# A fused attention and two-MLP kernel: the score stage gets more buffers, its loops are written out, and eight matrix products are put ahead of it

## The chip, the cores and the metric

The kernel runs on one core of one Trainium2 chip. The metric is the device time of one execution in microseconds (us); lower is better. Three executions of the kernel before took 1205.88, 1205.89 and 1206.69 us, with a median of 1205.89 us.

The core has five instruction streams that run side by side and meet at semaphores: TensorE (PE; its weight loads are shown apart as PEld), VectorE (DVE), ScalarE (ACT), GpSimd (POOL) and SyncE (SP). SP does no arithmetic here; it issues all the transfers between HBM and on-chip memory, which 16 DMA engines carry out.

## The reference

For N = 6016 tokens of C = 256 channels, in float32:

```python
qn = q / (norm(q, axis=tokens) + 1e-6)      # every channel is normed over the tokens
kn = k / (norm(k, axis=tokens) + 1e-6)
s  = kn.T @ qn / tau                        # 256 x 256: the score, a sum over all tokens
a  = softmax(s, axis=-1)
x  = v @ a
h  = x @ w_in                               # 256 -> 2048
x2 = (h * clip(h + 3, 0, 6) / 6) @ w_out    # 2048 -> 256 (called w_mid in the kernel)
y  = (silu(x2 @ w_gate) * (x2 @ w_val)) @ w_out2   # 256 -> 1536 -> 256
```

The score is a sum over all 6016 tokens, so nothing behind the softmax can begin before all of q and k has been read.

## The kernel before

Each float32 operand is cut in two parts, a rounded one ("hi") and what is left of it ("lo"), both in a type that TensorE takes at full rate. A product is then three products: hi by hi, hi by lo and lo by hi.

**The stages.** First the score stage: q and k come in by chunks of tokens, are cut in parts, and TensorE sums the score over the tokens. Then a short softmax of 256 x 256. Then `win` (the weight w_in) is multiplied with the softmax, which gives `eff`, so that v goes straight to the hidden layer. Then 12 blocks of tokens run through both MLPs. The block loop takes by far most of the time, and TensorE sets its pace.

**The score stage in detail.** Each of the 128 partitions holds 47 tokens (`TPP`). They are read in 14 chunks of 1, 2, 2, 4, then eight of 4, then 4 and 2 tokens for each partition. I call them chunk 0 to chunk 13. For each chunk:

- SP (lines 256 to 272) issues the load of k and that of q, into `k_raw[c % 2]` and `q_raw[c % 2]`. From chunk 2 on it first waits until the chunk two places back has been cut (`chunk_cut`) and squared (`squared`). With each of the eight looped chunks it also loads one 512-column piece of `win`.
- ACT (function `chunk`, lines 368 to 380) rounds k into the hi half of `k_parts` (line 372), rounds q into the hi half of `q_parts` (line 375), and squares q into `q_sq` (line 379). Ahead of line 372 it waits for k and, from chunk 2 on, for `chunk_used` of the chunk two places back: TensorE must have read those parts. With a looped chunk it also rounds the piece of `win` (line 385).
- DVE (lines 505 to 519) subtracts to get the lo half of k (line 507) and of q (line 510, which raises `chunk_cut`), and adds the squares to `sq_sums` (line 518).
- PE (lines 701 to 727) waits for `chunk_cut` and runs, for each token of a partition and each half `m` of the channels, three products: lines 715, 719 and 724. I call these three a group; there are 47 x 2 = 94 groups. The last product of a chunk raises `chunk_used`.

There are two buffers each for `q_raw`, `k_raw`, `q_parts` and `k_parts`, and one `q_sq`. The eight looped chunks are a loop of four rounds of two chunks on ACT, DVE and PE; the others are written out.

**Behind the score stage.** SP issues, in this order and as soon as it gets there: four pieces of w_mid, the first block of v, the two halves of w_gate (into `gate_raw`), and the two halves of w_val (into `val_raw`). Then DVE and ACT do the softmax; PE transposes it and runs `keep_busy` products on `ident` in its pauses (line 747). DVE rounds the halves of gate and val (line 611) between the pieces of `eff`, and POOL subtracts to get the lo parts of the weights.

Every wait is on a semaphore, and each engine runs its own list in order. Nothing waits on a clock time.

Of the kernel before, what the change touches and what calls it, by code (L numbers as in the profile page):

```python
# [30 lines left out]
P = 128  # L31


def attention_mlp_mlp(nc, q, k, v, tau, w_in, w_mid, w_gate, w_val, w_out, out):
# [17 lines left out]
    assert sum(chunk_tokens) == TPP and LOOPED % 2 == 0 and len(FIRST) % 2 == 0  # L52
    PAIRS = (len(FIRST) // 2, (len(FIRST) + LOOPED) // 2)
# [51 lines left out]
    with ctx:  # L105
# [15 lines left out]
        gate_hi, gate_lo, gate_raw = cut_pair("gate", [P, CT, F2])  # L121
        val_hi, val_lo, val_raw = cut_pair("val", [P, CT, F2])
# [26 lines left out]
        q_raw = [sb(f"q_raw{n}", [P, CH, C], F32, early) for n in range(2)]  # L149
        k_raw = [sb(f"k_raw{n}", [P, CH, C], F32, early) for n in range(2)]  # L150
        q_parts = [sb(f"q_parts{n}", [P, CH, 2, C], F32R, early) for n in range(2)]
        k_parts = [sb(f"k_parts{n}", [P, CH, 2, C], F32R, early) for n in range(2)]
        q_sq = sb("q_sq", [P, CH, C], F32, early)
# [4 lines left out]
        x2_hi, x2_lo = (sb(n, [P, CT, BLOCK], F32R) for n in ("x2_hi", "x2_lo"))  # L158
        y_nat = sb("y_nat", [P, BLOCK // SQ, GC])
# [15 lines left out]
        q_loaded = [sem(f"q_loaded{n}") for n in range(2)]  # L175
        k_loaded = [sem(f"k_loaded{n}") for n in range(2)]
        win_loaded = [sem(f"win_loaded{n}") for n in range(2)]
# [74 lines left out]
        def _(sp):  # L252
# [3 lines left out]
            for c, n in enumerate(chunk_tokens):  # L256
                if c >= 2:
                    sp.wait_ge(chunk_cut, c - 1)
                    sp.wait_ge(squared, c - 1)
                sp.dma_start(k_raw[c % 2][:, 0:n, :], k_v[:, t0:t0 + n, :])\  # L260
                    .then_inc(k_loaded[c % 2], 16)
                sp.dma_start(q_raw[c % 2][:, 0:n, :], q_v[:, t0:t0 + n, :])\
                    .then_inc(q_loaded[c % 2], 16)
                t0 += n
                piece = c - len(FIRST)
                if 0 <= piece < IN_PIECES:
                    if piece >= 2:
                        sp.wait_ge(win_hi_ready, piece - 1)
# [3 lines left out]
                        .then_inc(win_loaded[c % 2], 16)  # L272
# [94 lines left out]
        def _(act):  # L367
            def chunk(c, b, n, peeled=False):
                act.wait_ge(k_loaded[b], 8 * (c - b) + 16)
                if not peeled:  # L370
                    act.wait_ge(chunk_used, c - 1)
# [5 lines left out]
                if not (peeled and b == 0):  # L377
                    act.wait_ge(sums_updated, c)
# [531 lines left out]
```

## Time and profile before

| what | value |
|---|---|
| median of three runs | 1205.89 us (1205.88 to 1206.69) |
| the profiled execution: span of its instructions | 1204.4 us |
| PE busy | 1188.8 us, 99% of the span |
| DVE, ACT, POOL busy | 579.0, 499.1, 63.1 us |
| first product of the score on PE | 5.44 us |
| first product of the softmax's tail on PE (line 739) | 65.76 us |
| bytes moved | 33.80 MB, of them 256 to 275 GB/s in the first 60 us |

The span runs from the first to the last instruction of the profiled execution; the run time of 1205.89 us also holds some 1.5 us that lie around it. In the rows below a time is in us from the start of the span. A row of a timeline gives the start, the length, the engine, the line, the operation, and the names and shapes of what is written and read; in brackets stands how long the engine sat idle before it and what it had waited for. PE's products overlap in its pipeline, so the pace is read from the distance between two starts, not from the length.

### The profile page before, as it was taken

How to read it: one execution, taken by the hardware profiler on the slowest of the kernel's cores; microseconds unless marked ns; L12 is line 12 of the kernel's file. 1: busy time of each engine (PE TensorE's matmuls, PEld its weight loads, DVE VectorE, ACT ScalarE, POOL GpSimd, SP SyncE). 2: the span in 40 equal slices, each digit the busy share in tenths (PEclk: the TensorE clock that was granted, in tenths of full speed). 3: DMA queues.
4: the chain of work that ended last, by engine and by line, in shares of the span. 5: the costliest groups of instructions: out<-in, count | busy, mean ns of one | idle time of the engine just before them, and what ended most of it. 6: DMA issues, size and time to landing. Idle time of an engine off the chain costs nothing.

```text
span 1204.4 us, 14574 instructions
## 1 busy us (share of the span) xinstructions
PE 1188.8 (99%) x5270; PEld 985.6 (82%) x5270; DVE 579.0 (48%) x846; ACT 499.1 (41%) x818; POOL 63.1 (5%) x51
## 2 busy tenths in 40 slices
PE   7999999999999999999999999999999999999998
PEld 6887888888888888888888888888888888888998
DVE  6787535535534534534543543543553553453443
ACT  6764424424424434433433442442442442343342
POOL 2359000000000000000000000000000000000000
PEclk9999999999999999999999999999999999999999
DMA  7760001001001000000000000100100100000000
GB/s 256 275 211 18 1 1 35 0 0 35 0 0 27 8 0 17 17 0 17 17 0 16 19 0 0 35 0 0 35 0 0 30 0 0 18 1 1 18 1 14
DMA packets 59250, 33.80 MB, mean 28 GB/s; under 512 B 50528, under 2 KB 54368, under 8 KB 59232
## 3 DMA queue, kind: packets, MB, share of 16 engines
q1 hardware_dynamic: 59232, 33.56, 9.5%
q8 instruction: 11, 0.18, 0.1%
q14 instruction: 7, 0.06, 0.0%
HBM read 27.39 MB, written 6.16 MB: 28 GB/s over the span
## 4 chain that ended last, share of the span: by engine, by line
PE 95%; DVE 2%; ACT 1%; issue 1%; DMA 0%; SPq 0%; DVEq 0%; ACTq 0%
PE ps L795 53%; PE ps L829 37%; PE ps L715 2%; PE ps L719 2%; PE ps L724 1%; DVE act_full L642 0%; ACT act_hi L466 0%; DVE eff_lo L619 0%; DVE val_hi L611 0%; DMA k_raw<-in_k 0%; DVE act_lo L631 0%; DVE v_t L584 0%; DVE k_parts L507 0%; ACT mid_hi L444 0%; ACT eff_hi L439 0%
## 5 line engine op out<-in xcount | busy, mean ns | idle before, releaser
L466 ACT ACTIVATE act_hi<-act_full 128x512 fp32r<-128x512 f32 (+1 forms) x336 | 209.4, 623 | 375.7 <-DVE act_full L651 211.9
L631 DVE TENSOR_TENSOR act_lo<-act_full,act_hi 128x512 fp32r<-128x512 f32 (+1 forms) x336 | 235.8, 702 | 233.2 <-ACT act_hi L466 233.2
L651 DVE TENSOR_TENSOR act_full<-factor,ps 128x512 f32<-128x512 f32 (+1 forms) x144 | 97.5, 677 | 241.5 <-PE ps L795 240.7
L642 DVE SCALAR_TENSOR_TENSOR act_full<-factor,ps 128x512 f32<-128x512 f32 (+1 forms) x192 | 128.9, 671 | 111.1 <-ACT factor L452 109.6
L452 ACT ACTIVATE factor<-ps 128x512 f32<-128x512 f32 (+1 forms) x192 | 112.9, 588 | 130.5 <-PE ps L795 130.5
L829 PE MATMUL ps<-act_hi,mid_hi 128*128 128x512 f32 (+1 forms) x384 | 151.5, 395 | 2.3 <-DVE act_lo L631 2.2
L829 PE MATMUL ps<-act_hi,mid_lo 128*128 128x512 f32 (+1 forms) x384 | 149.4, 389 | 0.0
L795 PE MATMUL ps<-vt_hi,eff_lo 128*128 128x512 f32 (+1 forms) x384 | 148.8, 388 | 0.0
L795 PE MATMUL ps<-vt_hi,eff_hi 128*128 128x512 f32 (+1 forms) x384 | 148.5, 387 | 0.0
L458 ACT ACTIVATE factor<-ps 128x512 f32<-128x512 f32 (+1 forms) x144 | 84.7, 588 | 151.4 <-PE ps L795 150.6
L829 PE MATMUL ps<-act_lo,mid_hi 128*128 128x512 f32 (+1 forms) x384 | 147.2, 388 | 0.0
L795 PE MATMUL ps<-vt_lo,eff_hi 128*128 128x512 f32 (+1 forms) x384 | 145.8, 385 | 0.0
L795 PE MATMUL ps<-x_hi,gate_hi 128*128 128x512 f32 (+1 forms) x288 | 112.9, 392 | 0.7 <-ACT x_hi L483 0.7
L795 PE MATMUL ps<-x_lo,val_hi 128*128 128x512 f32 (+1 forms) x288 | 112.8, 392 | 0.0
L795 PE MATMUL ps<-x_hi,val_lo 128*128 128x512 f32 (+1 forms) x288 | 112.3, 390 | 0.0
L795 PE MATMUL ps<-x_hi,val_hi 128*128 128x512 f32 (+1 forms) x288 | 112.2, 390 | 0.0
L795 PE MATMUL ps<-x_hi,gate_lo 128*128 128x512 f32 (+1 forms) x288 | 112.2, 389 | 0.0
L829 PE MATMUL ps<-act_hi,wout_hi 128*128 128x512 f32 (+1 forms) x288 | 112.1, 389 | 0.0
L829 PE MATMUL ps<-act_hi,wout_lo 128*128 128x512 f32 (+1 forms) x288 | 111.9, 389 | 0.0
L795 PE MATMUL ps<-x_lo,gate_hi 128*128 128x512 f32 (+1 forms) x288 | 110.3, 390 | 0.0
L829 PE MATMUL ps<-act_lo,wout_hi 128*128 128x512 f32 (+1 forms) x288 | 110.1, 389 | 0.0
L829 PEld LDWEIGHTS ps<-act_hi,mid_hi 128*128 128x128 f32 x384 | 72.1, 188 | 19.4 <-DVE act_lo L631 5.0
(93 smaller groups left out, 1348.1 us busy)
## 6 DMA issues: line engine op xcount, KB each, us to landing
v_nat<-in_v SPq DMA_DIRECT2D x44, 128.0 KB, 2.7
out<-y_nat SPq DMA_DIRECT2D x44, 128.0 KB, 2.1
k_raw<-in_k SPq DMA_DIRECT2D x10, 512.0 KB, 3.9
q_raw<-in_q SPq DMA_DIRECT2D x10, 512.0 KB, 4.8
win_raw<-in_moe_w_in SPq DMA_DIRECT2D x8, 256.0 KB, 5.0
mid_raw<-in_moe_w_out SPq DMA_DIRECT2D x4, 512.0 KB, 7.1
gate_raw<-in_moe_w_gate SPq DMA_DIRECT2D x2, 768.0 KB, 6.1
val_raw<-in_moe_w_val SPq DMA_DIRECT2D x2, 768.0 KB, 8.6
```

The source lines that it names most:

```text
L452: nc.scalar.activation(factor[:, 0:w], H[bank_of(b)][:, 0:w], ACT.Relu, scale=1.0 / 6.0, bias=0.5).then_inc(factor_ready, 1)
L458: nc.scalar.activation(factor[:, 0:w], H[bank_of(b)][:, 0:w], ACT.Silu)\
L466: nc.scalar.activation(act_hi[:, slot, 0:w], act_full[t % 2][:, 0:w], ACT.Copy)\
L631: nc.vector.tensor_tensor(act_lo[:, slot, 0:w], act_full[t % 2][:, 0:w], act_hi[:, slot, 0:w].bitcast(F32), ALU.subtract)\
L642: nc.vector.scalar_tensor_tensor(act_full[t % 2][:, 0:w], factor[:, 0:w], 1.0, H[bank_of(b)][:, 0:w], ALU.min, ALU.mult)\
L651: nc.vector.tensor_tensor(act_full[t % 2][:, 0:w], factor[:, 0:w], H[bank_of(b + 1)][:, 0:w], ALU.mult)\
L715: nc.tensor.matmul(S[m][:, :], hi, q_parts[b][:, t, :, :], start=begin, stop=end, skip_group_check=True)
L719: nc.tensor.matmul(GRAM[:, C * m:C * (m + 1)], hi, k_parts[b][:, t, :, :].rearrange("p h (c t) -> p t h c", t=CT)[:, m], start=begin and m ...
L724: last = nc.tensor.matmul(S[m][:, C:2 * C], lo, q_parts[b][:, t, 0, :], start=False, stop=end, skip_group_check=True)
L795: last = nc.tensor.matmul(o, w[:, m, cols], x[:, m, 0:n_tok], start=n == 0, stop=n == len(parts) - 1)
L829: last = nc.tensor.matmul(o[m][:, 0:n_tok], cols(w[:, j, :], m), a[:, slot, 0:n_tok], start=first and m not in begun, stop=final and x >= 4)
```

## The change

It does five things, all in the score stage or its memory:

1. `q_raw` and `k_raw` get four buffers each, `q_parts` and `k_parts` three each, and `q_sq` two. The waits go with it: SP's load of chunk c waits for chunk c-4 instead of c-2, ACT's rounding of k for PE's use of chunk c-3 instead of c-2, and ACT's square for the sum of chunk c-2 instead of c-1.
2. The room comes from `gate` and `val`, which no longer have memory of their own but lie over the score stage's buffers. So SP waits for the last chunk to be cut and squared ahead of the loads of gate, and for PE's use of the last chunk ahead of the loads of val.
3. Each piece of `win` has a semaphore of its own, and its load no longer waits for the rounding of a piece two places back.
4. The loops of the score stage on ACT, DVE and PE are written out.
5. PE runs eight products of `ones` by `ones` ahead of chunk 0, as soon as POOL has written `ones`.

```diff
+    RAWS = 4
+    PARTS = 3
+    SQUARES = 2
+    WARM = 8
...
         mid_hi, mid_lo, mid_raw = cut_pair("mid", [P, FT1, C])
-        gate_hi, gate_lo, gate_raw = cut_pair("gate", [P, CT, F2])
-        val_hi, val_lo, val_raw = cut_pair("val", [P, CT, F2])
...
         early = ExitStack()
         win_hi, win_lo, win_raw = cut_pair("win", [P, CT * F1], early)
-        q_raw = [sb(f"q_raw{n}", [P, CH, C], F32, early) for n in range(2)]
+        q_raw = [sb(f"q_raw{n}", [P, CH, C], F32, early) for n in range(RAWS)]
...
-        q_parts = [sb(f"q_parts{n}", [P, CH, 2, C], F32R, early) for n in range(2)]
+        q_parts = [sb(f"q_parts{n}", [P, CH, 2, C], F32R, early) for n in range(PARTS)]
...
-        q_sq = sb("q_sq", [P, CH, C], F32, early)
+        q_sq = [sb(f"q_sq{n}", [P, CH, C], F32, early) for n in range(SQUARES)]
         sq_sums = sb("sq_sums", [P, CH, C], F32, early)
         early.close()
         wout_hi, wout_lo, wout_raw = cut_pair("wout", [P, FT2, C])
 
         x2_hi, x2_lo = (sb(n, [P, CT, BLOCK], F32R) for n in ("x2_hi", "x2_lo"))
+        gate_hi, gate_lo, gate_raw = cut_pair("gate", [P, CT, F2])
+        val_hi, val_lo, val_raw = cut_pair("val", [P, CT, F2])
...
             for c, n in enumerate(chunk_tokens):
-                if c >= 2:
-                    sp.wait_ge(chunk_cut, c - 1)
-                    sp.wait_ge(squared, c - 1)
...
+                slot = c % RAWS
+                if c >= RAWS:
+                    sp.wait_ge(chunk_cut, c - RAWS + 1)
+                    sp.wait_ge(squared, c - RAWS + 1)
...
                 piece = c - len(FIRST)
                 if 0 <= piece < IN_PIECES:
-                    if piece >= 2:
-                        sp.wait_ge(win_hi_ready, piece - 1)
...
             load_v(v_b[0])
+            sp.wait_ge(chunk_cut, CHUNKS)
+            sp.wait_ge(squared, CHUNKS)
             load_halves(gate_raw, w_gate, gate_loaded)
+            sp.wait_ge(chunk_used, CHUNKS)
             load_halves(val_raw, w_val, val_loaded)
...
         def _(act):
-            def chunk(c, b, n, peeled=False):
-                act.wait_ge(k_loaded[b], 8 * (c - b) + 16)
-                if not peeled:
-                    act.wait_ge(chunk_used, c - 1)
...
+            def chunk(c, n):
+                slot, part = c % RAWS, c % PARTS
+                act.wait_ge(k_loaded[slot], 16 * (c // RAWS) + 16)
+                if c >= PARTS:
+                    act.wait_ge(chunk_used, c - PARTS + 1)
...
+                if c >= SQUARES:
+                    act.wait_ge(sums_updated, c - SQUARES + 1)
...
         def _(pe):
...
+            def keep_busy(count, square):
+                for _ in range(count):
+                    nc.tensor.matmul(Q_SQ[:, 128:128 + P], square[:, :], square[:, :],
+                                     start=True, stop=True)
+
+            pe.wait_ge(consts_ready, 1)
+            keep_busy(WARM, ones)
```

Three places show the new order. SP's list from its first load of q and k, before (the number behind a buffer's name is the buffer):

```order
L260 DMA k_raw0<-in_k 128x256
L262 DMA q_raw0<-in_q 128x256
L260 DMA k_raw1<-in_k 128x512
L262 DMA q_raw1<-in_q 128x512
L260 DMA k_raw0<-in_k 128x512 [waits squared,chunk_cut]
L262 DMA q_raw0<-in_q 128x512
L260 DMA k_raw1<-in_k 128x1024 [waits squared,chunk_cut]
L262 DMA q_raw1<-in_q 128x1024
```

The same part of SP's list in the changed kernel, with its first waiting load:

```order
L264 DMA k_raw0<-in_k 128x256
L266 DMA q_raw0<-in_q 128x256
L264 DMA k_raw1<-in_k 128x512
L266 DMA q_raw1<-in_q 128x512
L264 DMA k_raw2<-in_k 128x512
L266 DMA q_raw2<-in_q 128x512
L264 DMA k_raw3<-in_k 128x1024
L266 DMA q_raw3<-in_q 128x1024
L264 DMA k_raw0<-in_k 128x1024 [waits squared,chunk_cut]
```

The loads of chunks 2 and 3 no longer wait for anything; the first that waits is that of chunk 4, for chunk 0.

ACT's list over chunks 2 and 3, before:

```order
L372 ACTIVATE k_parts0<-k_raw0 128x2x256 [waits chunk_used,k_loaded0]
L375 ACTIVATE q_parts0<-q_raw0 128x2x256 [waits q_loaded0]
L379 ACTIVATE q_sq<-q_raw0 128x512 [waits sums_updated]
L372 ACTIVATE k_parts1<-k_raw1 128x4x256 [waits chunk_used,k_loaded1]
L375 ACTIVATE q_parts1<-q_raw1 128x4x256 [waits q_loaded1]
L379 ACTIVATE q_sq<-q_raw1 128x1024 [waits sums_updated]
```

and in the changed kernel:

```order
L378 ACTIVATE k_parts2<-k_raw2 128x2x256 [waits k_loaded2]
L381 ACTIVATE q_parts2<-q_raw2 128x2x256 [waits q_loaded2]
L385 ACTIVATE q_sq0<-q_raw2 128x512 [waits sums_updated]
L378 ACTIVATE k_parts0<-k_raw3 128x4x256 [waits chunk_used,k_loaded3]
L381 ACTIVATE q_parts0<-q_raw3 128x4x256 [waits q_loaded3]
L385 ACTIVATE q_sq1<-q_raw3 128x1024 [waits sums_updated]
```

Chunk 2 no longer waits for PE, and chunk 3 waits for PE's use of chunk 0, where it waited for that of chunk 1.

PE's list from its start, in the changed kernel (before, the row that waits for `chunk_cut` came right behind the branch; its lines were 715, 719 and 724):

```order
L696 UNCONDITIONAL_BRANCH [waits barrier_Pool_Activation_PE_DVE_SP_release]
L702 MATMUL ps2<-ones 128x128 [waits consts_ready]
L702 MATMUL ps2<-ones 128x128 x7
L723 MATMUL ps0<-q_parts0,k_parts0 128x512 [waits chunk_cut]
L727 MATMUL ps6<-k_parts0 128x256
L732 MATMUL ps0<-q_parts0,k_parts0 128x256
```

The eight products stand ahead of the first wait for a chunk.

## Rows read from the trace of the kernel before

**Rows 1.** The page: the span, and busy time of each engine.

```profile
span 1204.4 us, 14574 instructions
PE 1188.8 (99%) x5270; PEld 985.6 (82%) x5270; DVE 579.0 (48%) x846; ACT 499.1 (41%) x818; POOL 63.1 (5%) x51
```

**Rows 2.** Busy time by stretch, of PE, PEld, DVE, ACT, POOL; a stretch of blocks.

```profile
200.00:300.00 100.00, 100.00 (x433) 81.66 (x432) 45.95 (x69) 40.20 (x66) 0.00 (x0) 1.00 0.07 16
```

**Rows 3.** Timeline of PE in the score stage.

```profile
5.44 0.80 PE L715 MATMUL ps<-q_parts,k_parts 128*128 128x512 f32 x1 [5.44 <-DVE q_parts L510]
...
7.87 0.80 PE L715 MATMUL ps<-q_parts,k_parts 128*128 128x512 f32 x1 [0.35 <-DVE q_parts L510]
...
10.61 0.63 PE L715 MATMUL ps<-q_parts,k_parts 128*128 128x512 f32 x1
...
11.47 0.42 PE L715 MATMUL ps<-q_parts,k_parts 128*128 128x512 f32 x1
...
15.26 0.50 PE L715 MATMUL ps<-q_parts,k_parts 128*128 128x512 f32 x1 [1.24 <-DVE q_parts L510]
...
16.53 0.40 PE L715 MATMUL ps<-q_parts,k_parts 128*128 128x512 f32 x1
...
17.12 0.40 PE L715 MATMUL ps<-q_parts,k_parts 128*128 128x512 f32 x1
```

**Rows 4.** Timeline of ACT, chunks 1 to 3, and a piece of win.

```profile
5.86 0.63 ACT L372 ACTIVATE k_parts<-k_raw 128x512 fp32r<-128x512 f32 x1 [0.63 <-DMA k_raw<-in_k]
6.45 0.63 ACT L375 ACTIVATE q_parts<-q_raw 128x512 fp32r<-128x512 f32 x1
6.99 0.61 ACT L379 ACTIVATE q_sq<-q_raw 128x512 f32<-128x512 f32 x1
7.98 0.63 ACT L372 ACTIVATE k_parts<-k_raw 128x512 fp32r<-128x512 f32 x1 [0.38 <-DMA k_raw<-in_k]
...
11.75 1.06 ACT L372 ACTIVATE k_parts<-k_raw 128x1024 fp32r<-128x1024 f32 x1 [1.92 <-PE ps L724]
...
18.23 0.62 ACT L385 ACTIVATE win_hi<-win_raw  x1
```

**Rows 5.** Timeline of DVE, chunks 1 and 3.

```profile
7.13 0.69 DVE L510 TENSOR_TENSOR q_parts<-q_raw,q_parts 128x512 fp32r<-128x512 f32 x1
7.73 0.68 DVE L518 TENSOR_TENSOR sq_sums<-sq_sums,q_sq 128x512 f32<-128x512 f32 x1
...
12.84 1.22 DVE L507 TENSOR_TENSOR k_parts<-k_raw,k_parts 128x1024 fp32r<-128x1024 f32 x1 [2.21 <-ACT k_parts L372]
13.98 1.22 DVE L510 TENSOR_TENSOR q_parts<-q_raw,q_parts 128x1024 fp32r<-128x1024 f32 x1
```

**Rows 6.** Timeline of SP: issue of loads of k, chunks 2 and 3.

```profile
5.41 0.33 SPq L260 DMA_DIRECT2D k_raw<-in_k  x1
...
7.84 0.33 SPq L260 DMA_DIRECT2D k_raw<-in_k  x1
```

**Rows 7.** Busy time by stretch; last two columns: DMA engines' share, GB/s.

```profile
4.50:5.00 0.50, 0.00 (x0) 0.00 (x0) 0.25 (x2) 0.49 (x2) 0.00 (x0) 1.00 0.91 348
...
5.50:6.00 0.50, 0.50 (x1) 0.44 (x2) 0.26 (x1) 0.14 (x1) 0.00 (x0) 1.00 0.13 49
...
11.50:12.00 0.50, 0.50 (x4) 0.44 (x4) 0.00 (x0) 0.25 (x1) 0.00 (x0) 1.00 1.00 401
```

**Rows 8.** Timeline of POOL: `ones` is written.

```profile
1.63 0.20 POOL L328 MEMSET ones<- 128x128 f32 x1
```

**Rows 9.** Timeline of PE: eleven `keep_busy` products, two instructions each.

```profile
66.29 2.62 PE L747 MATMUL ps<-ident 128*128 128x128 f32 x22
```

**Rows 10.** Timeline of DVE: the first rounding of gate and of val.

```profile
72.65 0.92 DVE L611 CAST gate_hi<-gate_raw 128x1536 fp32r<-128x1536 f32 x1
...
80.86 1.98 DVE L611 CAST val_hi<-val_raw 128x1536 fp32r<-128x1536 f32 x1
```

**Rows 11.** The page, loads: KB each, us from issue to landing (median).

```profile
val_raw<-in_moe_w_val SPq DMA_DIRECT2D x2, 768.0 KB, 8.6
```

More of the change, by code:

```diff
@@ L51, in attention_mlp_mlp @@
     CHUNKS = len(chunk_tokens)
-    assert sum(chunk_tokens) == TPP and LOOPED % 2 == 0 and len(FIRST) % 2 == 0
-    PAIRS = (len(FIRST) // 2, (len(FIRST) + LOOPED) // 2)
+    assert sum(chunk_tokens) == TPP
+    RAWS = 4
+    PARTS = 3
+    SQUARES = 2
+    WARM = 8
     VDMA = 16 * GROUPS
@@ L172, in attention_mlp_mlp @@
         EFF = ps[4:8]
[L175 to L177 removed]
+        q_loaded = [sem(f"q_loaded{n}") for n in range(RAWS)]
+        k_loaded = [sem(f"k_loaded{n}") for n in range(RAWS)]
+        win_loaded = [sem(f"win_loaded{n}") for n in range(IN_PIECES)]
         tau_loaded = sem("tau_loaded")
@@ L391, in load_table @@
                 nc.scalar.activation(table[:, :], ones[:, 0:1], func).then_inc(table_written, 1)
-            for c, n in enumerate(FIRST):
-                chunk(c, c % 2, n, c < 2)
-            with act.Fori(*PAIRS) as i:
-                for b in range(2):
-                    chunk(2 * i + b, b, CH)
-                    win_piece(2 * i + b, b)
-            for c in range(CHUNKS - len(FINAL), CHUNKS):
-                chunk(c, c % 2, chunk_tokens[c])
+            for c, n in enumerate(chunk_tokens):
+                chunk(c, n)
+                if 0 <= c - len(FIRST) < IN_PIECES:
+                    win_piece(c - len(FIRST))
             act.wait_ge(consts_ready, 1)
@@ L517, in chunk @@
                 dve.wait_ge(squared, c + 1)
[L518 to L527 removed]
+                nc.vector.tensor_tensor(sq_sums[:, 0:n, :], sq_sums[:, 0:n, :],
+                                        q_sq[c % SQUARES][:, 0:n, :], ALU.add)\
+                    .then_inc(sums_updated, 1)
+            for c, n in enumerate(chunk_tokens):
+                chunk(c, n)
             steps = [0]
@@ L698, in _, with chunk @@
         def _(pe):
-            def chunk(c, b, n, first, final):
+            def keep_busy(count, square):
[4 more added lines that the diff above has]
+            keep_busy(WARM, ones)
+            def chunk(c, n, first, final):
+                b = c % PARTS
                 pe.wait_ge(chunk_cut, c + 1)
@@ L727, in chunk @@
                 last.then_inc(chunk_used, 1)
-            for c, n in enumerate(FIRST):
-                chunk(c, c % 2, n, c == 0, False)
-            with pe.Fori(*PAIRS) as i:
-                chunk(2 * i, 0, CH, False, False)
-                chunk(2 * i + 1, 1, CH, False, False)
-            for c in range(CHUNKS - len(FINAL), CHUNKS):
-                chunk(c, c % 2, chunk_tokens[c], False, c == CHUNKS - 1)
+            for c, n in enumerate(chunk_tokens):
+                chunk(c, n, c == 0, c == CHUNKS - 1)
             pe.wait_ge(q_diag_ready, CT)
@@ L741, in _ @@
                              start=True, stop=True).then_inc(q_row_ready, 1)
-            def keep_busy(count):
-                for _ in range(count):
-                    nc.tensor.matmul(Q_SQ[:, 128:128 + P], ident[:, :], ident[:, :],
-                                     start=True, stop=True)
-            keep_busy(11)
+            keep_busy(11, ident)
             for m in range(CT):
```

62 lines of the change are left out of this document (26 added, 36 removed).

## The prediction, as it was put on record before the changed kernel ran

> **What bounds the kernel now.** I read the page first, then the busy time by stretch, then the timelines of the first 70 us engine by engine. The page shows PE busy for 1188.8 of 1204.4 us [rows 1], and in the blocks of tokens it has no gap at all: 100.00 of 100.00 us [rows 2]. Nothing in the change touches those blocks, so a gain can only come from the start, and at most the time in which PE stands still or runs slowly there.
>
> The score stage has two such losses. The first is a start at half pace: from 10.61 to 11.47 one group takes 0.86 us, while from 16.53 to 17.12 it takes 0.59, and the same 512-column product is 0.63 long before 11.47 and 0.42 at it [rows 3]. That is TensorE's lower level of 1.2 GHz, held until 6.0 us after the first product at 5.44. (The granted-clock column reads 1.00 there, but has no record that early; the lengths decide.) The second loss is waiting: 0.35 us ahead of chunk 1 at 7.87 and 1.24 us ahead of chunk 3 at 15.26 [rows 3]. From 15.26 on groups follow each other at 0.59 us to the end of the stage, with every chunk cut in time. So **15.26, the first product of chunk 3, is the time that the change has to move**, and what lies behind follows it.
>
> Why 15.26? The chain runs backward: PE waits for DVE's q of chunk 3, which begins at 13.98 and lasts 1.22; its k began at 12.84, having waited for ACT [rows 5]; ACT's k began at 11.75 after 1.92 us of waiting for PE [rows 4], because the parts it writes were still being read as chunk 1. So the slow PE delays ACT, and ACT delays PE.
>
> **The change part by part.** *More buffers, at the start.* Chunk 1 stays as it is: its data land at 5.86 on ACT, and PE begins it at 7.87 [rows 3, 4]; no buffer changes that. Behind it:
>
> - ACT: the square of chunk 1 begins at 6.99, and 512-wide steps follow each other in 0.54 to 0.59 us [rows 4]. Chunk 2's k then begins at 7.55 (7.98 before, when it waited for a load issued only at 5.41 [rows 4, 6]), its q at 8.1, its square at 8.7, and chunk 3's k at 9.25 in place of 11.75. It needs chunk 0's parts free, which PE has read long before. It ends 1.06 later, at 10.31.
> - DVE: its sum of chunk 1 is at 7.73 and steps of this size are 0.60 apart [rows 5], so chunk 2 is done by about 10.1; chunk 3's k begins when ACT's has ended, at 10.34, its q 1.14 later (12.84 to 13.98 [rows 5]) at 11.48, which ends at 12.70. PE could begin chunk 3 at 12.75.
> - PE: chunks 1 and 2 are 8 groups. At full pace: 7.87 + 0.10 (the first product behind a pause lasts 0.50 instead of 0.40 [rows 3]) + 8 x 0.59 = 12.69. So PE and DVE come out together.
>
> Chunk 3 begins at 12.75, 15.26 - 12.75 = 2.5 us earlier, if the loads keep up.
>
> *The loads.* Ahead of chunk 3's q lie 2.25 MB in the list, 0.75 of them as before. Those 0.75 MB are nearly through at 5.5: the rate falls from 348 to 49 GB/s there [rows 7]. Now 1.5 MB more follow without a pause. At 348 GB/s for the first 0.5 MB (2 KB pieces) and 401 for the other [rows 7] that is 1.5 + 2.6 = 4.1 us, to 9.6, and q of chunk 1 landed nearly 1 us after its bytes had almost all gone by (ACT takes it at 6.45 [rows 4]). So q lands at 10.0 to 10.6, and ACT wants it at 9.25 + 0.96 = 10.2. That costs 0 to 0.4 us; I take 0.1, since DVE has slack of none. **Gain: 2.4 us**, between 2.1 and 2.6.
>
> *Behind chunk 3.* PE needs 8 x 0.59 = 4.7 us for a chunk, ACT three steps of 0.95 to 1.06 and 0.62 for win [rows 4], 3.7 in all, DVE 3 x 1.14 = 3.4. Both run ahead, and 1.25 MB per chunk at 401 GB/s take 3.3 us. Nothing else waits. The third part buffer buys nothing here that the trace shows missing: no wait stands behind 15.26.
>
> *The eight products.* POOL has written `ones` at 1.83 [rows 8]. Eleven such products are 22 instructions in 2.62 us, 0.119 each, at the higher level [rows 9]; 16 instructions take 1.9 us at that and 3.8 at half pace. They end between 3.7 and 5.7 us. Chunk 0 is ready at 5.4: a delay of at most 0.3 us, and it has its cover, since PE waits for chunk 1 until 7.87 anyway and chunk 0 is two groups (1.7 us at half pace). What they buy is the higher level earlier. The first product moves from 5.44 to about 1.9; the same 6.0 us later is 7.9, when chunk 1 begins. That it holds over PE's pause before 7.87 is shown by the 1.24 us pause at 15.26, behind which the pace is 0.59 at once [rows 3]. Each us by which it comes later than 7.87 costs (0.86 - 0.59)/0.86 = 0.31 us.
>
> *Gate, val and the written-out loops.* Gate's loads wait until the last chunk is cut. DVE first takes gate at 72.65 and val at 80.86 [rows 10]. Val can start only when PE has read the last chunk, at about 65.5 - 2.4 = 63.1. With its 8.6 us to land [rows 11] it is there at 72, wanted at 80.86 - 2.4 = 78.5: 6 us to spare. Queued behind this wait on SP are only the next block of v and wout. Gate goes earlier still, for the cuts run two chunks ahead of PE. Cost: nothing, and 1 us for each us by which a load came later than that. Written-out loops cost nothing either: no row shows PE waiting at a turn of its loop, before or behind.
>
> The sum is against the profiled execution: 1204.4 - 2.4 = 1202.0 us of span, and with the same 1.5 us around it that separates the span from the median, **1205.89 - 2.4 = 1203.5 us**.
>
> **The rivals.** *A, the clock rises late.* If products on a constant do not count, or the pause before 7.87 makes it begin anew, PE is at half pace until about 11.47 as now, and chunk 2 ends as now, at 11.47 + 4 x 0.59 = 13.83, with chunk 3 at once behind it. Gain 1.4, **1204.5 us**. For it: the present run took 6.0 us to rise and had a pause of 0.35 in them [rows 3]. Against: the products on `ident` are of this kind, and the pace behind them is full. The Trainium skill (TensorE: Matmul & The Clock Gate, "What's actually happening") says that the number of slow products at a start differs from run to run of one kernel; by that the time would fall between mine and A's from one execution to the next. One trace cannot show it.
>
> *B, slower: the loads share the engines.* If the six loads now queued at once ran side by side and not one behind the other, q of chunk 1 would land with the last of them, at 10.0 to 10.6 in place of 6.45, and chunk 1 would begin at about 11.7. Chunks 1 and 2 at full pace then end at 16.5, 1.3 us later than now: **1207.2 us**; at half pace at 18.6, 3.3 later. It decides from a chunk 1 that begins after 15.26 - 4.8 = 10.4. Against it: k and q of chunk 1, issued together, were taken 0.59 apart and k first [rows 4]. The Trainium skill (DMA: Bandwidth & Descriptors, "Queues, rings and completion order") says that each DMA engine takes descriptors in the order of its ring; by that B cannot be.
>
> *C, the change doesn't do what it says.* Something else holds chunk 3 back, such as q landing at 11.5 or later, or val comes late after all. Half the gain, **1204.7 us**.
>
> **How the numbers follow.** Forecast 0.73, A 0.14, C 0.09, B 0.04. About 0.2%, or 2.4 us, is what a measurement of this kernel can tell from no change, and my forecast lies just there: 1203.48 is the bound. Of the forecast's own spread (1203.2 to 1203.8, and as much as 0.3 us of scatter) I put a little over half below the bound: the loads may be in time, or late; A and C fall within 0.2%. So faster 0.41, same 0.55, slower 0.04. The range takes in the best case (2.6, with scatter: 1203.0) and A and C: 1202.9 to 1204.9, which leaves out B and the tails.
>
> **What would show it.** In the changed profile: chunk 1 still begins at about 7.9; chunk 2 follows without a pause; chunk 3's first product is at 12.7 to 13.1; the group pace is 0.59 from chunk 1 on; the products on `ones` stand between 1.9 and 5.7; the first rounding of gate and val sit 2.4 us earlier with no wait for a load. I am wrong if chunk 1 begins after 8.5 (B), if groups at 0.86 reach into chunk 2 (A), if ACT waits for q of chunk 3 past 11 (C), or if the stage gains and a later stage gives it back.

## The result: faster, but in a place that the change was not thought to touch

The changed kernel took 1196.12 us (median of 4 runs, 1196.06 to 1197.19), the kernel before 1206.29 beside it (4 runs, 1205.88 to 1206.76). The ratio is 0.9918, with an interval of 0.9904 to 0.9932. By the bound of 0.2% it is faster, by 10.2 us where 2.4 were forecast, and the time lies 6.8 us below the lower end of the range.

The page of the changed kernel, span and busy time, answers to [rows 1]:

```profile
span 1195.2 us, 14541 instructions
...
PE 1183.5 (99%) x5286; PEld 988.6 (83%) x5286; DVE 586.7 (49%) x846; ACT 498.9 (42%) x818; POOL 59.7 (5%) x51
```

PE has 16 instructions more than before, 3.8 us of work that is new at the start, and is busy for 5.3 us less all the same. That points at products that became shorter, not at a wait removed. The stretch of blocks of [rows 2], in the changed kernel (busy us and count of PE, PEld, DVE, ACT, POOL; then granted clock, DMA share, GB/s):

```profile
200.00:300.00 100.00, 100.00 (x436) 82.17 (x436) 46.72 (x69) 40.20 (x66) 0.00 (x0) 1.00 0.06 15
```

PE is without a gap and at a granted clock of 1.00 both times, but in the same 100 us it does 436 instructions in place of 433. The first and the last products of the block loop (start, length) bound what that is worth. Of the kernel before:

```profile
82.51 0.39 PE L795 MATMUL ps<-vt_hi,eff_hi 128*128 128x512 f32 x1
...
1198.88 0.51 PE L829 MATMUL ps<-act_lo,wout_hi 128*128 128x384 f32 x2
```

and of the changed kernel:

```profile
81.59 0.39 PE L792 MATMUL ps<-vt_hi,eff_hi 128*128 128x512 f32 x1
...
1189.78 0.51 PE L826 MATMUL ps<-act_lo,wout_hi 128*128 128x384 f32 x2
```

The loop begins 0.92 us earlier, which is the whole gain of the start, and lasts 1108.19 us in place of 1116.37: **8.2 us of the 9.1 lie in the block loop**. Which products became faster is read from the costliest groups of instructions (busy us, mean ns of one). Of the kernel before:

```profile
L829 PE MATMUL ps<-act_lo,mid_hi 128*128 128x512 f32 (+1 forms) x384 | 147.2, 388 | 0.0
...
L795 PE MATMUL ps<-x_lo,val_hi 128*128 128x512 f32 (+1 forms) x288 | 112.8, 392 | 0.0
...
L795 PE MATMUL ps<-x_hi,val_hi 128*128 128x512 f32 (+1 forms) x288 | 112.2, 390 | 0.0
```

and of the changed kernel:

```profile
L826 PE MATMUL ps<-act_lo,mid_hi 128*128 128x512 f32 (+1 forms) x384 | 147.4, 389 | 0.0
...
L792 PE MATMUL ps<-x_hi,val_hi 128*128 128x512 f32 (+1 forms) x288 | 110.7, 384 | 0.0
L792 PE MATMUL ps<-x_lo,val_hi 128*128 128x512 f32 (+1 forms) x288 | 110.7, 384 | 0.0
```

The products with val went from 390 and 392 ns to 384, those with mid stayed. These lengths overlap, since one product starts before the one ahead of it ends; what sets the time is the distance from one start to the next. Between the following two rows lie six products with val and six with gate, twelve steps in all. Of the kernel before:

```profile
606.15 0.40 PE L795 MATMUL ps<-x_hi,val_hi 128*128 128x512 f32 x1
...
608.95 0.39 PE L795 MATMUL ps<-x_hi,val_hi 128*128 128x512 f32 x1
```

and of the changed kernel:

```profile
601.84 0.39 PE L792 MATMUL ps<-x_hi,val_hi 128*128 128x512 f32 x1
...
604.56 0.39 PE L792 MATMUL ps<-x_hi,val_hi 128*128 128x512 f32 x1
```

The twelve steps take 2.80 us before and 2.72 after, 233 and 227 ns each. Averaged over all such rows between 130 and 1100 us, from the start of a product to the start of the next, 512-column products with gate and val take 232.8 ns before and 227.2 after. Those with mid take 230.9 to 235.9 in both kernels, with wout 233, with eff and vt 227 to 229. There are 12 blocks x 12 steps x 2 weights x 6 products, 1728 with gate and val: 1728 x 5.6 ns = 9.7 us, a little too much, since the last block is shorter. The 8.2 us of this trace hold one loss that the kernel before does not have: from 94.56 to 98.22 nine products run at half pace (shown further down). Those nine take 1.6 us more than at the full pace, but the loop as a whole does not: in experiments 1 and 4 (below), where gate and val start on multiples of 256 too and no such loss is seen, it lasts 1107.55 and 1107.59 us, 0.6 less than here. So the loop's gain without that loss is 8.8 us.

What those products read differently is only the address. The built programs give the byte at which each buffer starts in a partition. In both kernels `mid_hi` starts at 16512, that is 128 past a multiple of 256. `gate_hi` starts at 49280 before, also 128 past one, and `gate_lo`, `val_hi`, `val_lo` likewise; in the changed kernel, laid over the score buffers, they start at 104960, 117248, 129536 and 141824, all multiples of 512. `eff`, `vt`, `x2`, `act` and `wout` start at multiples of 512 in both. So the theory was: **an operand of TensorE that starts off some round address costs about 6 ns per product, and moving gate and val to save memory moved them onto one.**

The start of the run went less well than forecast. PE in the score stage of the changed kernel, against [rows 3]:

```profile
1.89 3.78 PE L702 MATMUL ps<-ones 128*128 128x128 f32 x16 [1.89 <-POOL ones L333]
5.32 0.74 PE L723 MATMUL ps<-q_parts,k_parts 128*128 128x512 f32 x1
...
8.52 0.51 PE L723 MATMUL ps<-q_parts,k_parts 128*128 128x512 f32 x1 [1.52 <-DVE q_parts L513]
...
10.01 0.63 PE L723 MATMUL ps<-q_parts,k_parts 128*128 128x512 f32 x1
...
11.72 0.63 PE L723 MATMUL ps<-q_parts,k_parts 128*128 128x512 f32 x1
...
12.58 0.47 PE L723 MATMUL ps<-q_parts,k_parts 128*128 128x512 f32 x1
...
14.40 0.40 PE L723 MATMUL ps<-q_parts,k_parts 128*128 128x512 f32 x1
```

The products on `ones` stand where they were forecast. But chunk 1 begins at 8.52 in place of 7.87, and after 1.52 us of waiting; from 10.01 to 12.58 the groups take 0.86 us, the lower level, and chunk 3 begins at 14.40, only 0.86 us earlier than before. The windows say the same by the granted clock, the third number from the end:

```profile
5.00:10.00 5.00, 3.48 (x16) 2.85 (x15) 3.41 (x7) 3.29 (x6) 0.00 (x0) 0.93 0.97 322
10.00:15.00 5.00, 5.00 (x23) 4.49 (x23) 4.56 (x6) 4.68 (x6) 0.00 (x0) 0.73 1.03 418
```

0.73 over 10 to 15 is half (1.2 GHz) until about 12.7 and full (2.4 GHz) from there. The clock had risen at about 6 us and fell at 9.31. Chunk 1 came late because of its data. ACT, against [rows 4]:

```profile
5.33 0.63 ACT L378 ACTIVATE k_parts<-k_raw 128x512 fp32r<-128x512 f32 x1 [0.37 <-DMA k_raw<-in_k]
7.12 0.63 ACT L381 ACTIVATE q_parts<-q_raw 128x512 fp32r<-128x512 f32 x1 [1.15 <-DMA q_raw<-in_q]
...
11.54 1.06 ACT L381 ACTIVATE q_parts<-q_raw 128x1024 fp32r<-128x1024 f32 x1 [0.18 <-DMA q_raw<-in_q]
```

It takes q of chunk 1 at 7.12 where it was 6.45, after 1.15 us of waiting for the load. Gate and val, against [rows 10], were as forecast: they are rounded as much earlier as the whole run is (0.94 us), and wait for no load:

```profile
71.71 0.92 DVE L610 CAST gate_hi<-gate_raw 128x1536 fp32r<-128x1536 f32 x1
...
79.91 1.98 DVE L610 CAST val_hi<-val_raw 128x1536 fp32r<-128x1536 f32 x1
```

### The profile page after: what moved, and what is told of

It reads as the page before. It is cut to its first block, busy times and chain, and to the rows that moved or that the text cites. A ratio compares the mean times of both kernels' runs of the same rounds, so it can differ in the third digit from the quotient of the medians.

```text
span 1195.2 us, 14541 instructions
## 1 busy us (share of the span) xinstructions
PE 1183.5 (99%) x5286; PEld 988.6 (83%) x5286; DVE 586.7 (49%) x846; ACT 498.9 (42%) x818; POOL 59.7 (5%) x51
## 4 chain that ended last, share of the span: by engine, by line
PE 96%; DVE 2%; ACT 1%; DMA 0%; issue 0%; SPq 0%; DVEq 0%
PE ps L792 53%; PE ps L826 38%; PE ps L723 2%; PE ps L727 2%; PE ps L732 1%; DMA q_raw<-in_q 0%; DVE eff_lo L618 0%; DVE val_hi L610 0%; DVE act_lo L630 0%; ACT act_hi L468 0%; ACT mid_hi L446 0%; DVE act_full L641 0%; ACT eff_hi L441 0%; DVE gate_hi L610 0%; SPq L264 0%
## 5 line engine op out<-in xcount | busy, mean ns | idle before, releaser
L630 DVE TENSOR_TENSOR act_lo<-act_full,act_hi 128x512 fp32r<-128x512 f32 (+1 forms) x336 | 235.5, 701 | 233.3 <-ACT act_hi L468 233.3
L650 DVE TENSOR_TENSOR act_full<-factor,ps 128x512 f32<-128x512 f32 (+1 forms) x144 | 97.4, 677 | 232.9 <-PE ps L792 232.8
```

Of the source, the lines that this page charges most:

```text
L630: nc.vector.tensor_tensor(act_lo[:, slot, 0:w], act_full[t % 2][:, 0:w], act_hi[:, slot, 0:w].bitcast(F32), ALU.subtract)\
L650: nc.vector.tensor_tensor(act_full[t % 2][:, 0:w], factor[:, 0:w], H[bank_of(b + 1)][:, 0:w], ALU.mult)\
```

## The experiments

A reserved buffer that nothing reads (`pad`, 4 bytes an element) shifts what is allocated behind it. Where such a pad is the whole edit, the instructions and their order are unchanged. Experiments 5 to 8 were executed once each; there the rows of the trace carry the argument, and not the time. A pace in ns is always the mean from the start of a product to the start of the next, by kind of product.

**1. The kernel before, with gate and val alone shifted.** This does the accidental part of the change without the change.

```diff
         mid_hi, mid_lo, mid_raw = cut_pair("mid", [P, FT1, C])
+        sb("pad0", [P, 96])
         gate_hi, gate_lo, gate_raw = cut_pair("gate", [P, CT, F2])
         val_hi, val_lo, val_raw = cut_pair("val", [P, CT, F2])
+        sb("pad1", [P, 32])
```

> The kernel before, with 384 unused bytes per partition ahead of gate and 128 behind val, and nothing else. Gate and val stay low in memory, but start at a multiple of 512 bytes (they started 128 bytes past one). In the block loop the products with gate and val followed each other in 232.8 ns in the kernel before and in 227.2 ns in the changed one; 1728 products of 5.6 ns make 9.7 us less what the last short block saves. Theory START (the start of the weights against a 512-byte boundary sets the pace): these products take 227 ns, and the time falls by 8 to 10 us to about 1197, with the score stage as before. Theory PLACE (it matters where in the memory the weights lie, or what they lie next to): no change, 1206. Theory CODE (the written-out score stage moves the block loop's instructions): no change, 1206.

Measured: 1197.40 us against 1206.89, ratio 0.992 (0.9904 to 0.9937). The score stage is the one of before: chunk 3 begins at 15.27. The stretch of blocks, a group of products with val, and the last product, in this kernel:

```profile
200.00:300.00 100.00, 100.00 (x437) 82.17 (x436) 46.49 (x69) 40.43 (x67) 0.00 (x0) 1.00 0.07 16
```

```profile
L797 PE MATMUL ps<-x_lo,val_hi 128*128 128x512 f32 (+1 forms) x288 | 110.7, 384 | 0.0
```

```profile
1190.06 0.51 PE L831 MATMUL ps<-act_lo,wout_hi 128*128 128x384 f32 x2
```

384 ns as in the changed kernel, 226.7 to 228.3 from start to start, and a loop that ends 8.8 us earlier from the same beginning at 82.51. **384 empty bytes in each partition ahead of gate, in the kernel before, give nearly all that the change gave.**

**2. The changed kernel, with gate and val shifted off again**, by 128 bytes. This is the change without its accident.

```diff
         x2_hi, x2_lo = (sb(n, [P, CT, BLOCK], F32R) for n in ("x2_hi", "x2_lo"))
+        sb("pad0", [P, 32])
         gate_hi, gate_lo, gate_raw = cut_pair("gate", [P, CT, F2])
         val_hi, val_lo, val_raw = cut_pair("val", [P, CT, F2])
+        sb("pad1", [P, 96])
```

> The changed kernel with 128 unused bytes per partition ahead of gate and 384 behind val: gate and val start 128 bytes past a multiple of 512 again, in their new place. START: the products with gate and val go back to 233 ns, and the time rises by 8 to 10 us to about 1205. PLACE and CODE: no change, 1196.

Measured: 1205.01 us against 1206.89, ratio 0.9986 (0.9976 to 0.9996). The products with val are back at

```profile
L794 PE MATMUL ps<-x_lo,val_hi 128*128 128x512 f32 (+1 forms) x288 | 112.8, 392 | 0.0
```

and at 231.5 to 234.3 ns from start to start. So the score stage, alone, is worth 1.9 us. In this execution the clock rose at 7.5 and did not fall, chunk 1 began at 8.36, chunk 3 at 13.60, and the last group of the stage at 63.36 (65.04 before). This is what the forecast of 2.4 us was about.

**3. The changed kernel, with mid on a multiple of 512 too.** If the start address is the cause, mid must gain as gate and val did.

```diff
+        sb("pad0", [P, 96])
         mid_hi, mid_lo, mid_raw = cut_pair("mid", [P, FT1, C])
+        sb("pad1", [P, 32])
```

> The changed kernel with 384 unused bytes ahead of w_mid and 128 behind it. The two halves of w_mid started 128 bytes past a multiple of 512 in both kernels, and their products took 232.8 ns in both; now they start at a multiple. START: their pace falls to 227 to 228 ns, 1152 products of about 5 ns, 5 to 6.5 us, so about 1190. PLACE and CODE: no change, 1196.

Measured: 1188.23 us against 1206.89, ratio 0.9844 (0.9828 to 0.9861), 8 us faster than the changed kernel, where 5 to 6.5 were expected. Products with mid now start every 226.6 to 226.8 ns, and their group reads

```profile
L828 PE MATMUL ps<-act_lo,mid_hi 128*128 128x512 f32 (+1 forms) x384 | 145.8, 385 | 0.0
```

What was not expected is that products with eff gained too, though eff stayed where it was: 228.3 ns on average in the changed kernel, 226.8 here. Most groups of six products with eff stand between groups with mid. In the changed kernel the first and the last of the six take 230.8 and 232.3 ns and the four between them 226.7; here the first takes 227.2 and the others 226.4 to 226.9. So part of what a badly placed weight costs is paid by its neighbours.

**4. Gate and val at 256 past a multiple of 512**, in the changed kernel: which boundary is wanted?

```diff
+        sb("pad0", [P, 64])
         gate_hi, gate_lo, gate_raw = cut_pair("gate", [P, CT, F2])
         val_hi, val_lo, val_raw = cut_pair("val", [P, CT, F2])
+        sb("pad1", [P, 64])
```

> The changed kernel with 256 unused bytes ahead of gate and 256 behind val. It tells what the boundary is. START with a boundary of 512 bytes (each weight load reads 512 bytes of a partition, and would then straddle one): the products with gate and val slow down to about 233 ns, 1205. START with a boundary of 256 bytes: no change, 1196. PLACE: no change, 1196.

Measured: 1196.96 us, ratio 0.9917 (0.9901 to 0.9934); gate and val at 226.7 to 228.3 ns. For these weights a multiple of 256 is enough.

**5. Smaller offsets**, in the changed kernel: mid at 32, gate at 64, val at 192 past a multiple of 256.

```diff
+        sb("pad1", [P, 40])
         mid_hi, mid_lo, mid_raw = cut_pair("mid", [P, FT1, C])
+        sb("pad2", [P, 24])
...
+        sb("pad3", [P, 16])
         gate_hi, gate_lo, gate_raw = cut_pair("gate", [P, CT, F2])
+        sb("pad4", [P, 32])
         val_hi, val_lo, val_raw = cut_pair("val", [P, CT, F2])
+        sb("pad5", [P, 16])
```

> The changed kernel with unused bytes between the weights, so that w_mid starts 32, gate 64 and val 192 bytes past a multiple of 256, and all else where it stood against 256. One look; the pace of the products is read from the trace, weight by weight. START, with a boundary of 256 bytes that a 512-byte weight read should not straddle more often than need be: all three are slow, 231 to 236 ns, as w_mid and gate were at 128; the time is then like that of the kernel with gate at 128, 1205. Rival, an offset of 128 alone is bad (two halves of one line): products with w_mid, gate and val at 227 ns, 1190. Rival, a boundary of 64 bytes: mid slow, gate and val fast, 1196.

Measured: 1202.57 us against 1206.91. Mid at 231.6 to 233.6 ns, gate at 233.2 to 233.4, val at 230.6 to 233.8: none of 32, 64 and 192 is spared. The group that stood at 384 ns reads

```profile
L797 PE MATMUL ps<-x_lo,val_hi 128*128 128x512 f32 (+1 forms) x288 | 111.9, 389 | 0.0
```

The time is 2.4 us below the 1205 that was expected. The pads around mid also moved wout, from a multiple of 512 to 256 past one, and its products went from 232.5 to 233.3 ns in experiment 2 to 230.3 to 231.5 here: 864 of them at about 2.1 ns are 1.8 us. For wout, whose weights are read with a step (experiment 10), 256 past a multiple of 512 is not the same as a multiple of 512; no run pursues this.

**6. The streamed operands off, the weights on.** In all these products the weights are gate, val, mid, eff or wout; x2, vt and act are streamed through. On top of experiment 3, where every weight is aligned:

```diff
+        sb("pad6", [P, 32])
         x2_hi, x2_lo = (sb(n, [P, CT, BLOCK], F32R) for n in ("x2_hi", "x2_lo"))
+        sb("pad7", [P, 96])
...
+        sb("pad8", [P, 32])
         vt_hi, vt_lo = (sb(n, [P, CT, BLOCK], F32R) for n in ("vt_hi", "vt_lo"))
+        sb("pad9", [P, 96])
...
+        sb("pad10", [P, 16])
         act_hi, act_lo = (sb(n, [P, RING + 1, BLOCK], F32R) for n in ("act_hi", "act_lo"))
```

> The kernel with all weights at a multiple of 512 bytes (1188.2 us), with x2 and vt shifted to 128 and act_hi, act_lo to 64 bytes past a multiple of 256: these are the streamed operands. START is about the weights alone: every pace stays (226 to 228 ns, 233 for wout), 1188. Rival, any operand of TensorE counts: products with x2, vt and act slow by about 6 ns each, 3888 of them, 1188 + 23 = 1211.

Measured: 1204.41 us, 16 more than experiment 3's 1188.23. Every kind of product is at 229.5 to 235.6 ns, those with eff too, which were always fast. In experiment 3 and here:

```profile
L794 PE MATMUL ps<-vt_lo,eff_hi 128*128 128x512 f32 (+1 forms) x384 | 145.7, 385 | 0.0
```

```profile
L799 PE MATMUL ps<-vt_lo,eff_hi 128*128 128x512 f32 (+1 forms) x384 | 148.6, 392 | 0.0
```

So it is not a matter of weights alone: either operand pays. The price on the streamed side is smaller than the rival had it. 4896 products stream x2, vt or act (the 3888 above is too few), so 16 us are some 3.3 ns for each, and those with wout, at 233 in experiment 3, are at 230.4 to 234.0, no slower on average.

**7. Hold the loads back.** Why is q of chunk 1 late in the changed kernel? Either the loads queued behind it share the way with it, or it is chance. On top of experiment 3, SP waits for k of chunk 0 before it issues chunk 2:

```diff
                 slot = c % RAWS
+                if c == 2:
+                    sp.wait_ge(k_loaded[0], 16)
```

> The kernel with all weights at a multiple of 512 bytes, in which SP holds the loads of chunk 2 back until k of chunk 0 has landed. In the changed kernel ACT took q of chunk 1 at 7.0 to 7.3 (6.45 before), and chunk 1 began at 8.4 to 8.7 on TensorE instead of 7.87. SHARE (the loads queued behind chunk 1 delay its own): q of chunk 1 is back at 6.4 to 6.6, chunk 1 at 7.85 to 8.0, and chunk 3 at 13.0 to 13.8. Rival (the landing differs for another reason): q of chunk 1 still at 7.0 or later.

Measured: 1189.41 us, 1.2 more than experiment 3. ACT takes q of chunk 1 and of chunk 2, and PE begins chunk 3, at

```profile
6.40 0.63 ACT L385 ACTIVATE q_parts<-q_raw 128x512 fp32r<-128x512 f32 x1
...
9.54 0.63 ACT L385 ACTIVATE q_parts<-q_raw 128x512 fp32r<-128x512 f32 x1 [1.46 <-DMA q_raw<-in_q]
```

```profile
14.84 0.51 PE L727 MATMUL ps<-q_parts,k_parts 128*128 128x512 f32 x1 [1.25 <-DVE q_parts L517]
```

Chunk 1 is at its old time of 6.40 and begins at 7.81 on PE. Three executions queue fewer loads behind it: 6.45 and 6.43 with the two buffers of before, 6.40 here. All nine that queue four chunks at once lie above them, from 6.55 to 7.80. So what is queued behind a load does delay it, by an amount that varies. But the loads held back then come late themselves: q of chunk 2 by 0.5 us against the changed kernel (9.01), and chunk 3 begins at 14.84. The wait is moved, not removed.

**8. Fill PE's pause.** On top of experiment 3, four more products on the constant stand behind chunk 0, so that PE stands still for less of the time before chunk 1:

```diff
                 chunk(c, n, c == 0, c == CHUNKS - 1)
+                if c == 0:
+                    keep_busy(4, ones)
```

> The kernel with all weights at a multiple of 512 bytes, with four more products of ones by ones between chunk 0 and chunk 1. In the changed kernel TensorE stood still for 1.5 us ahead of chunk 1, and in two of four traces the clock fell at 8.6 or 9.3 and came back at 12.0 or 12.7; there chunk 3 began at 14.4 to 14.6, in the other two at 13.6 and 13.8. PAUSE (the pause lets the clock fall): no fall between 5 and 20 us, chunk 3 at 13.6 to 13.9, where the cutting of chunk 3 ends. Rival (the fall has another cause, or comes at random): a fall is seen again in about half of such looks.

Measured: 1188.07 us, as experiment 3. Nothing is decided: the clock did not fall here, but it had not fallen in experiment 3 either, and q of chunk 1 landed late (taken at 7.80), so that chunk 1 began at 9.21.

**9. Without the eight products**, on top of experiment 3:

```diff
-    WARM = 8
+    WARM = 0
```

> The kernel with all weights at a multiple of 512 bytes (1188.2 us), without the eight products of ones by ones. What the products buy is the higher clock in chunks 1 and 2. With them chunk 3 began at 13.8 in that kernel. Without them the clock should rise some 6 us after the first product at 5.3, at about 11.4 as in the kernel before: chunks 1 (from 8.4) and 2 then need 3.5 groups at 0.86 and 4.5 at 0.59, until 14.1 to 14.5. PRODUCTS HELP: chunk 3 at 14.1 to 14.6, the time 0.3 to 0.8 us longer, 1188.5 to 1189.0. Rival (they are lost, since the cutting of chunk 3 ends only at 13.6 to 13.8 and the clock may fall again): chunk 3 at 13.8, the same time.

Measured: 1189.35 us against 1206.84, ratio 0.9855 (0.9839 to 0.9871), 1.1 us slower than with them. The clock rises only at 13.92 where about 11.4 was expected, in this group, and chunk 3 begins at 14.87 (13.83 in experiment 3), later than the 14.1 to 14.6 expected:

```profile
13.49 0.60 PE L725 MATMUL ps<-q_parts,k_parts 128*128 128x512 f32 x1
...
14.87 0.40 PE L725 MATMUL ps<-q_parts,k_parts 128*128 128x512 f32 x1
```

Without the products PE's own half pace holds chunk 3 back, since no wait stands ahead of it. In these two executions the last group of the stage begins at 64.56 without them and at 63.63 with them, so they are worth 0.9 us of the stage. How much of the whole time that is, is less sure: this execution also has a fall of the clock in the first block, at 95.84, which experiment 3's does not have. Three of its four executions show a mean granted clock of 0.997; the fourth, at 1.000, took 1188.38 us, where experiment 3 took 1188.23.

**10. Weights without a step.** Wout is aligned and pays 233 ns all the same. Its columns are read with a step of two elements. On top of experiment 3, POOL writes `wout_hi` in the order in which PE reads it (`wout_lo` stays as it was):

```diff
+                hi_v = flat(wout_hi)[:, cols].rearrange("p (t m c) -> p t m c", m=CT, c=P)
+                raw_v, lo_v = (flat(w)[:, cols].rearrange("p (t c m) -> p t m c", m=CT, c=P)
+                               for w in (wout_raw, wout_lo))
+                pool.tensor_copy(hi_v, raw_v).then_inc(wout_hi_ready, 1)
...
+                    pick = straight if w is wout_hi else cols
+                    last = nc.tensor.matmul(o[m][:, 0:n_tok], pick(w[:, j, :], m),
```

> The kernel with all weights at a multiple of 512 bytes, in which GpSimd writes the rounded half of w_out2 in another column order, so that TensorE reads its weights without a step of two elements; the other half keeps the step. The products with w_out2 took 233 ns in all kernels, though they start at a multiple of 512. STEP (a weight read of 1024 bytes with a step costs the same 6 ns as one that straddles): two of three of 864 products fall to 227, 3.4 us less, 1184.8. Rival (the pace of these products is set by what they write or stream): no change, 1188.2. If GpSimd becomes slow with the step and TensorE waits for w_out2, it shows as an idle time at about 125 us.

Measured: 1186.19 us against 1206.84, ratio 0.9831 (0.9815 to 0.9847), the fastest version, ahead of both kernels. The products with `wout_hi` start every 229 to 230 ns, those with `wout_lo` every 232.5. In experiment 3 and here:

```profile
L828 PE MATMUL ps<-act_hi,wout_hi 128*128 128x512 f32 (+1 forms) x288 | 112.1, 389 | 0.0
```

```profile
L832 PE MATMUL ps<-act_hi,wout_hi 128*128 128x512 f32 (+1 forms) x288 | 111.4, 387 | 0.0
```

The step is part of the cost, 2.0 us of the 3.4 expected. The edit also changes where a weight starts, since half of the stepped reads begin at the second element, 4 bytes past the multiple. That is not the reason: in experiment 3 the half that begins on the multiple (m = 0) takes 233.4 ns and the other 233.0. Why 229 to 230 and not 227 stays open.

## Why the prediction was wrong, step by step

*The step that failed* is the sentence on what bounds the kernel: "Nothing in the change touches those blocks, so a gain can only come from the start". No instruction of the blocks changed, but the place of their operands did. The prediction looked at gate's and val's move only for its waits and never asked at which byte they would lie. That was to be had before the run: the two kernels' addresses, and in the trace of before the two paces, products with eff and vt at 227 to 229 ns and those with gate, val and mid at 231 to 236, though all are of one shape. "PE has no gap" was read as "PE cannot be faster", and it was not true: the 100.00 of 100.00 us of [rows 2] held a second pace. Experiment 1 prices this term at 9.5 us, the prediction had it at nothing. With experiment 2's 1.9 us the two parts add to 11.4.

The change gave 10.2 against the kernel before as it ran beside it (1206.29 us), and 10.8 against the 1206.89 us from which experiments 1 and 2 are reckoned. The 0.6 us that are left are less than the spread of the kernel before itself (1206.15 to 1207.37 in the 13 executions beside those experiments). Falls of the clock do not explain them. The profiled execution of the changed kernel has two: one cost 0.3 to 0.7 us in the score stage (its last group begins at 64.10, and at 63.36 to 63.80 in experiments 2, 3, 5, 6, 8 and 10, which have no such fall), the other 0.6 in the block loop. But that execution is the slowest of the four, 1197.19 us at a mean granted clock of 0.997. The other three took 1196.06 to 1196.14 at 0.999, which is what the traces without a fall read here (0.999 or 1.000).

*The gain of the score stage*, 2.4 (2.1 to 2.6), was mis-sized. It was 1.9 by experiment 2, and 0.9 in the profiled execution of the changed kernel. Two terms were off, and each is one that a rival had named. All three signs of being wrong that the prediction gave for A, B and C were seen: groups at 0.86 in chunk 2 (from 11.72), chunk 1 after 8.5 (8.52), and ACT waiting for q of chunk 3 past 11 (11.54).

- "Chunk 1 stays as it is" fell. Chunk 1 began at 7.81 only where the loads were held, at 7.96 to 9.21 elsewhere. This is B's price in a small form: the loads queued behind it delay q of chunk 1, by 0.1 to 1.35 us and not by 4. The prediction put B aside because the Trainium skill (DMA: Bandwidth & Descriptors, "Queues, rings and completion order") has each engine take descriptors in ring order. That rule says who is taken first; it does not say that a landing is not delayed by what is taken behind it, and "by that B cannot be" drew too much from it. Experiment 7 shows the delay, not its mechanism.
- The loads of chunk 3 were reckoned to land at 10.0 to 10.6. ACT took q at 11.54, after a wait for it, and in experiment 3 at 11.45; C had set its mark at 11.5. Experiments 2 and 3, without a fall of the clock, show what that leaves: chunk 3 at 13.60 and 13.83, with PE waiting 0.26 and 0.41 us for DVE, where 12.75 was forecast. The sum used 348 and 401 GB/s; from 5 to 10 us 322 were moved.

*The clock.* That the products bring the rise forward was right: it came at 5.1 to 8.1, about 7.9 was forecast, and without them at 13.92 (experiment 9). The 6.0 us from the first product to the rise, which the forecast took from one trace, are not a constant: the twelve traces show 3.3 to 8.8. That the level "holds over PE's pause before 7.87" was shown for 1.24 us and then used for a pause that turned out longer. The pause ahead of chunk 1 in all executions that have the eight products:

| kernel | pause, us | chunk 1 begins | clock up to chunk 3 | chunk 3 begins |
|---|---|---|---|---|
| experiment 10 | 0.59 | 7.96 | stays | 14.03 |
| experiment 5 | 0.67 | 8.06 | stays | 13.96 |
| experiment 7 | 0.80 | 7.81 | stays | 14.84 |
| experiment 8 (pause filled in part) | 0.90 | 9.21 | stays | 14.04 |
| experiment 2 | 0.97 | 8.36 | stays | 13.60 |
| experiment 6 | 1.06 | 8.45 | stays | 13.87 |
| experiment 3 | 1.30 | 8.41 | stays | 13.83 |
| changed kernel | 1.52 | 8.52 | falls at 9.31 | 14.40 |
| experiment 4 | 2.04 | 8.69 | fallen by 8.69 | 14.56 |

It fell in the two executions with the longest pauses. A pause of that length does not always do it. Ahead of the third group of products with mid, PE waits 1.8 to 1.9 us in all twelve traces, and the clock falls behind that wait in three of them, the changed kernel and experiments 7 and 9:

```profile
94.00 0.50 PE L826 MATMUL ps<-act_hi,mid_hi 128*128 128x512 f32 x1 [1.88 <-DVE act_lo L630]
...
95.35 0.63 PE L826 MATMUL ps<-act_lo,mid_hi 128*128 128x512 f32 x1
...
98.22 0.39 PE L792 MATMUL ps<-vt_hi,eff_lo 128*128 128x512 f32 x1
```

but not in the kernel before, with the same wait:

```profile
94.96 0.51 PE L829 MATMUL ps<-act_hi,mid_hi 128*128 128x512 f32 x1 [1.86 <-DVE act_lo L631]
```

So the long pause that the late data of chunk 1 made is the likely reason for the fall, and whether one comes differs from one execution to the next; experiment 8, which was to show the reason, did not decide it. This is A's price (half pace into chunk 2) by another way than A's: the clock had risen in time and was lost again.

*What was right.* Chunk 3's first product did move, and what lies behind moved with it. The products on `ones` stand between 1.89 and 5.67. Gate and val cost nothing, and neither did the written-out loops: the stretch of blocks has no gap. That the change came out faster, for which the prediction had a chance of 0.41, is luck as far as the forecast goes: by experiment 2 the start gave 1.9 us, 0.16%, short of the 0.2% that the forecast had as the bound, and the rest came from addresses that it never looked at.

## What to carry to other kernels

Before a change that moves buffers is called harmless to a loop that only reads them, look up at which byte each operand of TensorE starts, before and after: here every operand on a multiple of 256 bytes was worth some 17 us of 1206 with no instruction changed, and one weight read without a step 2 more. Read the pace of the products by kind (start to start), and not only whether PE is without a gap; two kinds of the same shape with different paces are a finding to follow up. And what is queued early to be on time delays what is already on its way: ask it of the first transfer that somebody waits for.

## What the runs showed of the hardware

- Where every operand but the stepped wout starts at a multiple of 256 bytes, 512-column products of this type (fp32r) with the other weights start every 226.5 to 228.3 ns (experiments 3 and 10; at the granted clock of 2.4 GHz that is 2.24 to 2.26 columns per ns). With weights that start 32, 64, 128 or 192 bytes past one it is 230.6 to 235.9 (the kernel before, experiments 2 and 5), with streamed operands 64 or 128 past one 229.5 to 235.6 (experiment 6). By the Trainium skill (SBUF — State Buffer, "Operand start alignment") an operand must start at a multiple of its element size, 4 bytes here; all of these do, and the section speaks of what is legal and not of speed. The lengths of the weight loads (188 to 190 ns on average for all weights without a step, wherever they start) show 2 ns of the difference at most. Why the product takes longer is open.
- Weights read with a step of two elements cost about as much (233 ns, against 229 to 230 without the step) though they start on a round address (experiment 10). Here the weight load shows a difference. In experiment 3, with the step, and in experiment 10, without:

```profile
L828 PEld LDWEIGHTS ps<-act_hi,wout_hi 128*128 128x128 f32 x288 | 55.7, 194 | 10.4
```

```profile
L832 PEld LDWEIGHTS ps<-act_hi,wout_hi 128*128 128x128 f32 x288 | 54.1, 188 | 9.7
```

The longer load is not the whole of it: in experiment 5 it is as long (193 to 194 ns), and the products take 230.3 to 231.5.
- DVE and POOL slow each other. In the changed kernel DVE's two-input steps of 1024 columns take 1.21 to 1.23 us where POOL is idle. Where DVE's step begins while POOL subtracts, the two read:

```profile
17.18 2.33 DVE L521 TENSOR_TENSOR sq_sums<-sq_sums,q_sq 128x1024 f32<-128x1024 f32 x1
```

```profile
16.99 1.43 POOL L346 TENSOR_TENSOR win_lo<-win_raw,win_hi 128x512 fp32r<-128x512 f32 x1 [13.74 <-ACT win_hi L391]
```

In the kernel before, where DVE's step had begun first, it was POOL that took longer:

```profile
18.55 1.22 DVE L518 TENSOR_TENSOR sq_sums<-sq_sums,q_sq 128x1024 f32<-128x1024 f32 x1
```

```profile
18.93 2.00 POOL L341 TENSOR_TENSOR win_lo<-win_raw,win_hi 128x512 fp32r<-128x512 f32 x1 [15.67 <-ACT win_hi L385]
```

It costs PE nothing here: in the changed kernel it is busy for all of the 49 us from 15 to 64.
